# Gated linear attention and two expert layers on one core: half of the head pairs moved to the off-diagonal corners of the array

**Profiler page.** How to read it: one execution, slowest core, us unless ns; L and a number is a source line. 1 busy time by engine, 2 the same in 40 slices (tenths; PEclk the granted TensorE clock), 3 DMA queues, 4 the chain that set the end, 5 groups by cost and what they waited for, 6 DMA issues and landing times. The chain is left out here.

```text
span 1029.4 us, 21944 instructions
## 1 busy us (share of the span) xinstructions
PE 959.8 (93%) x9352; PEld 921.6 (90%) x9352; DVE 598.0 (58%) x1162; ACT 422.5 (41%) x886; POOL 192.3 (19%) x180
## 2 busy tenths in 40 slices
PE   2983579999999999999999999999999999999998
PEld 2972579899999999999999999999899999999998
DVE  3569957877877867868868867447322222222221
ACT  3233253473464364373463463467222222222222
POOL 3247702312412403403403400000000000000000
PEclk9995579999999999999999999999999999999999
DMA  9645033043042052051051010050110110110000
GB/s 263 191 124 162 2 59 58 3 90 50 3 97 44 6 99 38 10 101 32 14 99 30 17 33 1 3 230 1 70 46 1 46 47 1 46 47 6 19 24 24
DMA packets 105425, 57.51 MB, mean 56 GB/s; under 512 B 83056, under 2 KB 100976, under 8 KB 104816
## 3 DMA queue, kind: packets, MB, share of 16 engines
q1 hardware_dynamic: 105328, 56.11, 22.2%
HBM read 45.09 MB, written 11.01 MB: 54 GB/s over the span
## 5 line engine op out<-in xcount | busy, mean ns | idle before, releaser
L1256 DVE TENSOR_TENSOR product<-bank,a_copy 128x384 f32<-128x384 f32 x64 | 35.7, 559 | 222.4 <-PE bank L1282 222.4
L1070 PE MATMUL bank<-x_hi,w_in_hi 128*128 128x384 f32 x384 | 134.6, 351 | 5.7 <-DVE x_lo L902 5.7
L1070 PE MATMUL bank<-g_hi,w_out_hi 128*128 128x384 f32 x384 | 137.5, 358 | 0.0
L1280 PE MATMUL bank<-y_hi,w_hi 128*128 128x384 f32 x384 | 129.0, 336 | 2.3 <-SPq L1198 2.3
L1072 PE MATMUL bank<-x_hi,w_in_lo 128*128 128x384 f32 x384 | 129.4, 337 | 0.0
L1282 PE MATMUL bank<-y_hi,w_lo 128*128 128x384 f32 x384 | 129.3, 337 | 0.0
L1281 PE MATMUL bank<-y_lo,w_hi 128*128 128x384 f32 x384 | 129.1, 336 | 0.0
L1071 PE MATMUL bank<-x_lo,w_in_hi 128*128 128x384 f32 x384 | 129.0, 336 | 0.0
L1071 PE MATMUL bank<-g_lo,w_out_hi 128*128 128x384 f32 x384 | 128.8, 335 | 0.0
L1072 PE MATMUL bank<-g_hi,w_out_lo 128*128 128x384 f32 x384 | 128.8, 335 | 0.0
L621 ACT ACTIVATE g_hi<-gated 128x384 fp32r<-128x384 f32 x128 | 66.9, 523 | 145.3 <-DVE gated L908 144.8
(11 more groups left out here) (124 smaller groups left out, 1975.4 us busy)
## 6 DMA issues: line engine op xcount, KB each, us to landing
v_leaf<-in_v_dram SPq DMA_DIRECT2D x8, 576.0 KB, 6.7
v_rows<-in_v_dram SPq DMA_DIRECT2D x64, 72.0 KB, 2.7
middle<-middle_out SPq DMA_DIRECT2D x8, 576.0 KB, 2.8
out_dram<-out_rows SPq DMA_DIRECT2D x8, 576.0 KB, 3.4
w_rows<-in_moe_w_dram SPq DMA_DIRECT2D x8, 512.0 KB, 7.8
f_leaf<-in_f_logit_dram SPq DMA_DIRECT2D x24, 144.0 KB, 3.6
k_leaf<-in_k_dram SPq DMA_DIRECT2D x24, 144.0 KB, 3.5
q_leaf<-in_q_dram SPq DMA_DIRECT2D x24, 144.0 KB, 4.6
```

Source lines behind the costliest of these rows:

```text
L1070: nc.tensor.matmul(o, w[0], b[0], start=first, stop=False)
L1280: nc.tensor.matmul(o, w[0], b[0], start=first, stop=False)
```

**Old kernel.**

| | before |
|---|---|
| median of 3 runs | 1035.06 us (1034.34 to 1035.51) |
| the profiled execution | 1031.52 us, its span 1029.4 us |
| TensorE (PE) busy | 959.8 us, 93% |
| weight loads (PEld) busy | 921.6 us, 90% |
| VectorE (DVE) busy | 598.0 us, 58% |
| ScalarE (ACT) busy | 422.5 us, 41% |
| GpSimd (POOL) busy | 192.3 us, 19% |
| stage matmuls, line 1021 | 79.0 us busy, 1536 records |
| masked copies, line 853 | 66.0 us busy, 288 |

**Reference program.**

```python
f = 1.0 / (1.0 + np.exp(-f_logit))
for t in range(S):
    state = f[:, :, t, :, None] * state + np.einsum('bhd,bhe->bhde', k[:, :, t], v[:, :, t])
    y[:, :, t] = np.einsum('bhd,bhde->bhe', q[:, :, t], state)
x = y.transpose(0, 2, 1, 3).reshape(B * S, H * D)             # 3072 x 384
h = x @ w_in                                                  # 384 x 2048
g = where(h >= 1, h, where(h <= -1, 0, (h + 1) ** 2 / 4))
x = g @ w_out
out = (((x @ w1) * (x @ w2)) @ w3) @ w_last                   # 384 x 1024, 1024 x 1024, 1024 x 384
```

**Modification.** Five things change together.

1. For head pairs 2 and 3 the two heads swap their halves on the output side: the head on rows 0 to 47 of the array uses its columns 64 to 127, the other columns 0 to 63. Stage scores, k rows and v rows follow. Matmuls are issued in the order of four different corners. Two PSUM banks (`wide`) are taken as one buffer for a stage group of two chunks, a k rows group of three chunks, an update group and a y group; one stage group of before was one chunk in one bank.
2. The masked copies take two chunks and both banks at once: three copies for each two chunks, not six.
3. The state update is `state * total + update` in one instruction per head pair (four a chunk), in place of a product and a sum over all pairs. In odd units the last chunk's update is left out, and the state is set to zero.
4. In y, pairs 2 and 3 make their within-chunk and carried products in separate columns; ScalarE copies one, and VectorE adds the other.
5. All half steps of all units lie on one line of positions (32 a unit), so that a step of a unit can stand in any iteration; the tables have new values, among them negative ones, and the setup steps stand on the same line.

The diff, cut to its core:

```diff
-        banks = [ctx.enter_context(nc.psum_tensor(f"bank{i}", [P, 512], F32)) for i in range(8)]
+        banks = [ctx.enter_context(nc.psum_tensor(f"bank{i}", [P, BANK], F32)) for i in range(5)]
+        small_banks = ctx.enter_context(nc.psum_tensor("bank5", [P, 3, BANK], F32))
+        banks += [small_banks[:, i] for i in range(3)]
...
+    wide = given["small_banks"][:, 0:2]
...
-        K_AT, TOTAL_AT, Q_AT = (1, 4, 5, 5), 3, (0, 0, 3, 3)
-        VERSIONS_AT, Q_NEXT_AT, K_NEXT_AT = (3, 10), (8, 11), (11, 19)
-        STAGE_AT = ((6, 8, 8, 9, 10, 10), (14, 14, 16, 16, 18, 18))
-        LEAF_AT, KROW_AT, UPDATE_AT, Y_AT, X_AT = (2, 10, 12), (21, 21, 21), (22, 22, 24), (23, 23, 26), (26, 27, 28)
-        SPLIT = 29
...
-        W_IN_AT, W_OUT_AT = (14, 14, 14, 17, 17, 18), (18, 22, 23, 23, 24, 24, 24, 29)
+        ROUND = 2 * T1
+
+        K_AT, TOTAL_AT, Q_AT = (-7, -1, 0, 3), -1, (-1, 0, 2, 2)
+        VERSIONS_AT, Q_NEXT_AT, K_NEXT_AT = (3, 7), (7, 9), (8, 14)
+        STAGE_AT = ((5, 6, 8), (11, 13, 14))
+        LEAF_AT, KROW_AT, UPDATE_AT, Y_AT, X_AT = (5, 8, 13), (17, 21), (19, 25), (22, 23, 28), (23, 28, 29)
+        SPLIT = 30
...
+        W_IN_AT, W_OUT_AT = (11, 16, 16, 16, 16, 16), (16, 20, 20, 22, 22, 23, 25, 25)
...
+        main_places = sorted((ROUND * (u - 1) + at, n, u) for u in range(UNITS) for n, (at, step) in enumerate(steps))
...
+        def score_half(ab, pair):
+
+            return half_rows(ab ^ (pair // 2))
...
+            def corners(i):
+
+                return (0, i), (1, i), (0, i + PAIRS // 2), (1, i + PAIRS // 2)
...
-                    for pair in range(PAIRS):
-                        for ab in range(2):
-                            last = nc.tensor.matmul(bank[half_rows(ab), pair * W:(pair + 1) * W],
-                                                    kw[head_rows(ab), pair, n * CHUNK:(n + 1) * CHUNK],
-                                                    qv[head_rows(ab), pair * CHUNKS + n, :], start=True, stop=True)
+                    for c in range(2):
+                        at_ = (2 * n + c) * CHUNK
+                        for i in range(PAIRS // 2):
+                            for ab, pair in corners(i):
+                                o = pair % 2 * (BANK // 2) + c * W
+                                last = nc.tensor.matmul(wide[score_half(ab, pair), pair // 2, o:o + W],
+                                                        kw[head_rows(ab), pair, at_:at_ + CHUNK],
+                                                        qv[head_rows(ab), pair * CHUNKS + 2 * n + c, :], start=True, stop=True)
...
                         for lag in range(LAGS):
                             a, b = LAG_AT[lag] * c, (LAG_AT[lag] + LAGS - lag) * c
...
-                                nc.vector.copy_predicated(
-                                    put[:, :, :, (lag + 1) * c:4 * c],
-                                    msk[:, :, a:b].unsqueeze(1).to_broadcast([P, PAIRS, ns, b - a]), got[:, :, :, a:b])\
-                                    .then_inc(sems["masked"], 1)
...
+                            nc.vector.copy_predicated(put[:, :, :, (lag + 1) * c:4 * c],
+                                                      lag_mask.unsqueeze(1).to_broadcast([P, PAIRS, lag_mask.shape[1], b - a]),
+                                                      got[:, :, :, a:b]).then_inc(sems["masked"], 1)
...
-                            nc.vector.tensor_tensor(decayed[:], state[:, state_at(c)],
-                                                    tot64[:, :, c:c + 1].to_broadcast([R, PAIRS, D]), ALU.mult)\
-                                .then_inc(sems["decay"], 1)
...
-                                nc.vector.tensor_tensor(state[:, state_at(c + 1)], decayed[:], got, ALU.add)\
-                                    .then_inc(sems["state_new"], 1)
...
+                                for pair in range(PAIRS):
+                                    o = (c % G * PAIRS // 2 + pair % 2) * D
+                                    nc.vector.scalar_tensor_tensor(state[:, state_at((c + 1) % CHUNKS), pair],
+                                                                   state[:, state_at(c), pair], tot64[:, pair, c:c + 1],
+                                                                   wide[0:R, pair // 2, o:o + D], ALU.mult, ALU.add)\
+                                        .then_inc(sems["state_new"], 1)
...
+                            nc.vector.tensor_tensor(heads[:, ab], heads[:, ab],
+                                                    wide[:, 1 - ab, PAIRS * D:PAIRS * D * 3 // 2].rearrange("p (a d) -> p a d", d=D),
+                                                    ALU.add).then_inc(sems["y_add"], 1)
...
+                        if G * n + c == CHUNKS - 1 and u % 2:
+                            break
...
+            for pos in range(FIRST, ROUND * UNITS):
+                u, h = pos // ROUND, pos % ROUND
+                if pos >= 0 and h == 0:
+                    turn_of_units(u)
+                for step, unit in main_at(pos):
+                    if step[0] in ("x", "k", "tot", "q", "stage", "leaf", "krow", "update", "y"):
+                        attention(step, unit)
+                weights(pos)
+                if pos >= 0 and h % 2 and h // 2 + 2 < T1:
+                    up(h // 2 + 2, u)
+                elif pos >= 0 and h % 2 == 0 and h:
+                    down(h // 2 - 1, u)
```

More of the change, by code:

```diff
@@ L41 @@
 HEAD_ROWS = 64
+BANK = 512
 class Memory:
@@ L243, in first_part @@
[L243 to L248, removed]
@@ new lines, in first_part @@
+        steps += [(at, ("stage", st, n)) for st in range(2) for n, at in enumerate(STAGE_AT[st])]
+        steps += [(at, ("leaf", d)) for d, at in enumerate(LEAF_AT)] + [(at, ("krow", n)) for n, at in enumerate(KROW_AT)]
+        steps += [(at, ("update", n)) for n, at in enumerate(UPDATE_AT)] + [(at, ("y", n)) for n, at in enumerate(Y_AT)]
+        on_tensor = len(steps)
+        for st in range(2):
+            steps += [(VERSIONS_AT[st], ("versions", st)), (Q_NEXT_AT[st], ("q_next", st)), (K_NEXT_AT[st], ("k_next", st))]
@@ new lines, in first_part, with main_at, is_wide @@
+        steps.append((SPLIT, ("split",)))
+        main_places = sorted((ROUND * (u - 1) + at, n, u) for u in range(UNITS) for n, (at, step) in enumerate(steps))
+        FIRST, LAST = -3 * ROUND, ROUND * (UNITS - 1)
+        def main_at(pos):
+            return [(steps[n][1], u) for at, n, u in main_places if at == pos]
+        takes = [(u, steps[n][1]) for at, n, u in main_places if n < on_tensor]
+        def is_wide(n):
+            return takes[n][1][0] in ("stage", "krow", "update", "y")
@@ L252, in reader, with readers @@
+        held, since = [], 0
+        for n, (u, grp) in enumerate(takes):
+            if is_wide(n):
+                held.append((0, 1))
+                since = 0
+                continue
+            past = [takes[j][0] for j in range(n) if is_wide(j)]
+            nxt = [takes[j][0] for j in range(n, len(takes)) if is_wide(j)]
+            held.append((2,) if past and nxt and past[-1] == nxt[0] else ((since + 2) % 3,))
+            since += 1
+        def readers(grp):
             kind, n = grp[0], grp[-1]
@@ L279, in first_part, with bank_of, wait_bank @@
[L279 to L283, removed]
+            return ((name, n + 1),)
+        def bank_of(u, grp):
+            return att_bank[held[takes.index((u, grp))][0]]
+        def wait_bank(eng, u, grp):
+            n = takes.index((u, grp))
+            for bank in held[n]:
+                users = [j for j in range(n) if bank in held[j]]
+                if users:
+                    unit, user = takes[users[-1]]
+                    for name, count in readers(user):
+                        wait(eng, name, unit, count)
@@ new lines, in turned_high, with joined_copy @@
+            def turned_high(t):
+                for half in range(2):
+                    act.wait_ge(turned, 2 * t + half + 1)
+                    if t >= 2:
+                        act.wait_ge(joined, t - 1)
+                    nc.scalar.activation(turned_rows(0, t, half), h_bank[half][:], ACT.Copy).then_inc(turned_hi, 1)
+            def joined_copy(t):
+                act.wait_ge(joined, t + 1)
+                nc.scalar.activation(wj[t // 4][:, t % 4], y_acc[t % 2][:, 0:DM], ACT.Copy).then_inc(joined_ev, 1)
@@ new lines, in weights, with experts @@
+            def weights(pos):
+                if pos == LAST_AT - ROUND:
+                    last_high()
+                for step, t in joins_at(pos):
+                    (turned_high if step == "turn" else joined_copy)(t)
+                for n in pieces_at(pos):
+                    high_weights(n)
+            def experts(u, h):
+                if h == 0:
+                    ramp(0, u)
+                    if u:
+                        save(u - 1)
+                    high(0, u)
+                if h % 2 == 0 and h // 2 + 1 < T1:
+                    ramp(h // 2 + 1, u)
```

(68 more changed lines are left out.)

423 lines of the change are left out of this document (151 added, 272 removed).

**Predicted.** The prediction took TensorE to bound the steady state and VectorE the start. Its terms were 1035 - 20 (stages) - 1.5 (updates) + 3 (waits) - 5 (start), about 1012 us, range 1000 to 1028 us.

**Effect.** The edit saved 5.4% of the run time.

The changed kernel takes 978.33 us (977.10 to 980.75, 4 runs), the kernel before on the same chip 1034.70 us. The ratio is 0.9459 with a 95% interval of 0.9438 to 0.9479: 56 us faster.

A forecast was written before the change was run, and what follows sets the result against it.

The forecast's parts named there:

- a floor by weight loads of about 31 ns for a weight of 64 columns: In the small matmuls: weight loads set about 31 ns a record; stages fall to it from 46 ns, saving 20 us.
- Only TensorE's own time counts in the iterations: In steady state: TensorE is the bound, busy 88.66 of 90 us; VectorE's savings count only where TensorE waits for it.
- I expect 3 us of new waits: In the stages: groups hold both banks until masks are copied, three copies taking 1.2 us; 3 us of waits in all.
- Some 5 us off the start: In the start, bound by VectorE: fewer mask copies, the fused state update and earlier steps save some 5 us.
- The updates left out in odd units: In the state updates: those left out of every second unit give about 1.5 us.
- The rival of the prediction: In the stages: corners sharing rows do not stream at once, records stay at 46 ns; 1060 us at worst; slower 0.10.

**Why the forecast had the direction right and the size wrong.**

The forecast was 1012 us (1000 to 1028); the kernel took 978.33 us against 1034.70, a gain of 56 us where 23 were forecast.

**What made the kernel faster.** A head's small matmul uses half of the rows and half of the columns of the array, one of four corners; before the change the stage scores, k rows and state updates used only the two on the diagonal. These matmuls of two of the four head pairs moved to the other two, and matmuls on four corners overlap, in their weight loads as in their streams. With these pairs put back on the diagonal, all else as changed, the kernel took 1029.4 us, 51 us more, of which 1.5 lay in the second expert layer and aren't the corners': these are worth some 50 of the 56 us. With the stages alone back on the diagonal it took 1009.6 us (31 us more), with k rows and updates alone 996.1 us (18 us more).

**The step that failed: "a floor by weight loads of about 31 ns for a weight of 64 columns".** The prediction took the busy time of one line of the y group, 2.06 us for 64 records (a float32 matmul leaves two records), as 32 ns a record, saw that y already used four corners, and concluded that no group with weights of 64 columns could go below 31 ns, that k rows (31 ns) and updates (24 ns, weights of 48 columns) would stay and that stages would fall from 46 to 31 ns. But y's two lines alternate in the queue and overlap, so the time of one line counted the other's too. The starts in the timeline of the kernel before give 16 records in 0.23 us, 14.5 ns each, for the same 64-column weights. No such floor existed, and the proof stood in the trace before. Two groups of before (a stage, and k rows), each with the start of what follows it:

```profile
309.64 1.54 PE L1021 MATMUL bank<-q_versions,k_cols 48*64 48x96 f32 x32
311.10 0.44 PE L1070 MATMUL bank<-g_hi,w_out_hi 128*128 128x384 f32 x1
...
263.79 3.00 PE L1031 MATMUL bank<-ident,k_cols 48*64 48x48 f32 x96
266.72 0.45 PE L1070 MATMUL bank<-x_hi,w_in_hi 128*128 128x384 f32 x1
```

and after:

```profile
213.15 0.89 PE L1024 MATMUL bank<-q_versions,k_cols 48*64 48x96 f32 x32
213.97 0.55 PE L1006 MATMUL bank<-ident,y_leaf 96*128 96x96 f32 x4
...
239.03 0.92 PE L1035 MATMUL bank<-ident,k_cols 48*64 48x48 f32 x48
239.87 0.45 PE L1086 MATMUL bank<-x_hi,w_in_hi 128*128 128x384 f32 x1
```

Read in this way, for the three families:

| | before | after | gain a unit |
|---|---|---|---|
| stages, 192 records a unit | 1.46 us for 32, 45.6 ns | 0.82 us for 32, 25.6 ns | 3.8 us |
| k rows, 96 | 2.93 us for 96, 30.5 ns | 0.84 us for 48, 17.5 ns | 1.2 us |
| updates, 96 (after, 80 in odd units) | 1.57 us for 64, 24.5 ns | 0.69 us for 48, 14.4 ns | 1.0 us |

These are 6.0 us a unit and 42 us over the seven units at full clock, where the prediction had 2.9 and 20 us: 7 us were missed in the stages, 15 us in k rows and updates. In the iterations the kernel with these pairs on the diagonal was slower by 44 us (579.7 against 535.6 us). The first unit, at half clock, adds 5.5 us: its start was at 137.3 us on the diagonal and at 131.8 us with four corners.

**"Only TensorE's own time counts in the iterations"** was right. TensorE is busy 533.1 of 535.6 us there. With six masked copies in place of three the kernel took 978.1 us, no change, and with the state update unfused 982.2 us, with the iterations at 535.6 us as before that edit.

**"I expect 3 us of new waits"** was wrong in sign. TensorE's idle time in the iterations fell from 7.3 to 2.5 us, and in no iteration did it wait for the masked copies, though three copies of double size took 1.4 us and not the 1.2 us of the prediction. 4.2 us of the fall are seven gaps of 0.6 us, each between two y groups that stood in the same half step before, which the profile puts down to no wait; in the changed kernel the y groups stand in three half steps, and there is no such gap. With the four corners given up again the idle time stayed at 2.5 us, so this gain belongs to another part of the change. That it is the new place of the y groups is likely and was not tried.

**"Some 5 us off the start"** had the number (137.0 to 131.8 us), but not the reasons. The masked copies of two chunks took 1.4 us before and after; the fused update is worth 4 us (982.2 us with it undone), and the corners 5.5 us by themselves. That is more than the 5.2 us that were measured, so the rest of the change, the new order of steps among it, costs some 4 us there. That last figure is a difference of runs and was not tried alone.

**The updates left out in odd units** are 16 records at 14.4 ns in four units, 0.9 us (1.6 us at the 24.5 ns of before), close to the 1.5 us forecast. Not tried alone.

**What stays open in the iterations.** The matmuls' 42 us, the 0.9 us and the idle time's 4.8 us are 48 of the 51.6 us. About 1 us more is that a stage group of a single chunk, of which there were two a unit before, took 0.81 us for 16 records, 5 ns a record more than a group of two chunks. Some 2.5 us are not accounted for.

**What the prediction did not see:** the second expert layer, with unchanged code, went from 305 to 309 us. The mask tile grew from two parts to three and a small tile went, and so the tiles over which the layer's weights lie moved by 352 bytes. With the masks and three small tiles put elsewhere, so that these weights were at their old addresses, the layer was back at 305.3 us and the kernel at 974.3 us. This hid 4 us of the gain.

**The rival of the prediction**, two corners that share rows do not stream at once, is refuted by the same runs: a stage record went from 45.6 to 25.6 ns, by a factor of 1.8. Its sum was also added up wrongly: 1035 + 42 - 7 is 1070 us, not 1060, and with one wait of 1 us a unit it is 1035 us, not 1040.

**What to carry to other kernels.**

Where TensorE sets the time, small matmuls that use a half of the rows and a half of the columns should be laid out so that all four corners are in use; the groups here got faster by a factor of 1.7 to 1.8, and what has to follow is only the half on which the results and the next operands lie. Price a matmul by the distance between starts over a whole group and not by the busy time of one line: where two lines alternate, that counts the overlap twice. When a tile changes its size, look at what lies behind it in SBUF: code that nobody touched may get slower.

**What the runs showed of the hardware.**

- Four corners of the array work side by side, weight loads included: weights of 48x64 with 48 moving columns, each record with a weight load of its own, start every 17.5 ns on four corners and every 30.5 ns on two. The Trainium skill has this in TensorEngine Tiling (Array Packing), section "Key Properties": different tiles can load weights and multiply in parallel. The trace agrees, by a factor of 1.7 to 1.8 for twice the corners.
- The order of issue matters little: two corners for four matmuls and then the other two cost 3 us in all against strict turns (981.5 against 978.3 us), where the loss of two corners costs some 50. Longer runs on two corners were not tried.
- The pace of large matmuls at full clock depends on the SBUF addresses of their operands. The same 1728 matmuls took 309.1 us in one place and 305.3 us in another, 352 bytes away; with 32 bytes of padding the layer took 310 us. Both versions with the old addresses have 305.2 to 305.3 us, as the kernel before. Which relation of addresses is the good one stays open: only the return to the old place was tried with success.
- VectorE's products of two SBUF operands and GpSimd's work can hold each other up for longer than a single instruction: 9.88 us for a product of 1.35 us, and after a wait was put in front of GpSimd's work, 8.21 us for the next one. With VectorE's list longer, three of GpSimd's products took 11.25 us in place of 6.94. Moving GpSimd's seven low parts of the weights to VectorE brought 3 us (975.4 against 978.3 us).
